# Reordering the weight loads of an attention and mixture-of-experts kernel: one expert weight ahead of the last V, half of w_in ahead of the refills

### What does this kernel compute?

```python
# attention: B=4, H=8, S=768, D=64; chunks of 32 queries, 48 context keys + 8 memory keys
a = softmax(scale * q_c @ k_full.T); out[:, :, chunk] = a @ v_full
x = out.transpose(0, 2, 1, 3).reshape(3072, 512)

# soft mixture: 8 experts, 4 slots each, w1 (8, 512, 1024), w2 (8, 1024, 512)
logits = x @ phi
slot_input = softmax(logits, axis=0).T @ x
for e in range(8):
    slot_out[e] = np.maximum(slot_input[e] @ w1[e], 0.0) @ w2[e]
x = softmax(logits, axis=1) @ slot_out

# last layer: w_in (512, 1024), w_out (1024, 512)
h = x @ w_in
solu = h * softmax(h)
return (layernorm(solu) * g_ln) @ w_out
```

### Which lines change?

SyncE's order of issue changes. Weight 6 is issued as soon as round 15 is scored, and V of round 15 after it. V and Z are laid out as v_even, z_even, v_odd, z_odd, so that the place of weight 7 holds nothing that round 15's products read; weight 7 then waits for round 14's products and weight 8 for round 15's. w_in is split into two tensors: the first half gets a place of its own behind h1z and is issued after weight 9, ahead of weights 10 to 15, once the last slot products are done; the second half keeps its turn. The amount loaded stays the same.

```diff
-        (qk, kW, vW, Z, PT), end = layout(A, [
+        (qk, kW, v_even, z_even, v_odd, z_odd, PT), end = layout(A, [
             ("qk", [P, 2, S + KW], F32), ("kW", [P, 2, NC, KEYS], F32),
-            ("vW", [P, 2, NC, D + 1], F32), ("Z", [P, 2, T, 2, KEYS], F32), ("PT", [P, T, P], F32)])
+            ("v_even", [P, NC, D + 1], F32), ("z_even", [P, T, 2, KEYS], F32),
+            ("v_odd", [P, NC, D + 1], F32), ("z_odd", [P, T, 2, KEYS], F32), ("PT", [P, T, P], F32)])
+        vW, Z = (v_even, v_odd), (z_even, z_odd)
...
-        (c4, chi, h1z), _ = layout(A + 4 * SLOT, [
+        (c4, chi, h1z), BEHIND = layout(A + 4 * SLOT, [
...
-        w_in_sb = nc.alloc_sbuf_tensor_at("w_in_sb", [P, DC, F2], F32, offset=A + 2 * SLOT)
+        (w_in0,), _ = layout(BEHIND, [("w_in0", [P, DC, F2 // 2], F32)])
+        w_in_sb = (w_in0, nc.alloc_sbuf_tensor_at("w_in1", [P, DC, F2 // 2], F32, offset=A + 2 * SLOT))
...
+            def load_w_in(n):
+                cols = slice(n * DC * 512, (n + 1) * DC * 512)
+                sp.dma_start(w_in_sb[n][:].rearrange("p c f -> p (c f)"), w_in[:, cols]).then_inc(win_in[n], 16)
...
-                if it >= 2:
+                if 2 <= it < G - 1:
                     load_v(it)
...
             sp.wait_ge(scored, G)
             load_weight(sp, RS)
+            load_v(G - 1)
+            sp.wait_ge(pv_done, G - 1)
+            load_weight(sp, RS + 1)
             sp.wait_ge(pv_done, G)
-            load_weight(sp, RS + 1)
             load_weight(sp, RS + 2)
             sp.wait_ge(slot_mm, B - 1)
             load_weight(sp, RS + 3)
+            sp.wait_ge(slot_mm, B)
+            load_w_in(0)
...
             sp.wait_ge(w_used, W_IN + 1)
-            for n in range(2):
-                cols = slice(n * 512, (n + 1) * 512)
-                sp.dma_start(w_in_sb[:, :, cols], w_in.rearrange("p (n c f) -> p n c f", n=2, c=DC)[:, n])\
-                    .then_inc(win_in[n], 16)
+            load_w_in(1)
...
-                    last = pe.matmul(psum[c * NS:(c + 1) * NS, n, :], soT[:, c, :], w_in_sb[:, c, n * 512:(n + 1) * 512],
+                    last = pe.matmul(psum[c * NS:(c + 1) * NS, n, :], soT[:, c, :], w_in_sb[n][:, c, :],
```

More of the change, by code:

```diff
@@ L113, in program @@
             ("Y2", [P, DM], F32), ("soT", [P, DC, NS], F32), ("Mpart", [P, F2], F32), ("ctile", [P, 2, P], F32R)])
-        assert top[0] <= 229344, top[0]
         slot_of = list(range(RS + 4)) + [0, 1, 2, 6, 7, 9]
         W_IN, W_OUT, W_CT = 8, 3, 4
-        w_in_sb = nc.alloc_sbuf_tensor_at("w_in_sb", [P, DC, F2], F32, offset=A + 2 * SLOT)
+        (w_in0,), _ = layout(BEHIND, [("w_in0", [P, DC, F2 // 2], F32)])
+        w_in_sb = (w_in0, nc.alloc_sbuf_tensor_at("w_in1", [P, DC, F2 // 2], F32, offset=A + 2 * SLOT))
         wraw = nc.alloc_sbuf_tensor_at("wraw", [P, FC2, DM], F32, offset=RING + W_OUT * SLOT)
@@ L128, in program @@
         assert used <= RING + W_OUT * SLOT
+        assert top[0] <= 229344, top[0]
         psum = ctx.enter_context(nc.psum_tensor("psum", [P, 8, 512], F32))
@@ L233, in load_v @@
                 wait(sp, pv_done, g - 1)
-                sp.dma_start(vW[:, g % 2].rearrange("p c d -> p (c d)"), v_dram[g]).then_inc(v_in[g % 2], 16)
+                sp.dma_start(vW[g % 2][:].rearrange("p c d -> p (c d)"), v_dram[g]).then_inc(v_in[g % 2], 16)
             def load_piece(i):
@@ L392, in _ @@
                     act.wait_ge(shifted, it + 1)
-                    act.activation(Z[:, it % 2], Z[:, it % 2], ACT.Exp, scale=float(D) ** -0.5).then_inc(exped, 1)
+                    act.activation(Z[it % 2][:], Z[it % 2][:], ACT.Exp, scale=float(D) ** -0.5).then_inc(exped, 1)
                 b = batch_at(it, 4)
@@ L481, in _ @@
                     wait(dve, p_turned, it - 1)
-                    dve.tensor_tensor(Z[:, it % 2].rearrange("q t h k -> q h t k"), s,
+                    dve.tensor_tensor(Z[it % 2][:].rearrange("q t h k -> q h t k"), s,
                                       nmax[:].unsqueeze(3).to_broadcast([P, 2, T, KEYS]), ALU.subtract)\
@@ L706, in pv @@
                             last = pe.matmul(psum[j * CHUNK:(j + 1) * CHUNK, 4 + hh, t * (D + 1):(t + 1) * (D + 1)],
-                                             PT[rows, t, j * CHUNK:(j + 1) * CHUNK], vW[rows, p, CPT * t + j, :],
+                                             PT[rows, t, j * CHUNK:(j + 1) * CHUNK], vW[p][rows, CPT * t + j, :],
                                              start=True, stop=True, skip_group_check=True)
@@ L753, in turn_p @@
                     last = pe.transpose(psum[:, 2 + t // 4, t % 4 * P:(t % 4 + 1) * P],
-                                        Z[:, p, t].rearrange("q h k -> q (h k)"), ident)
+                                        Z[p][:, t].rearrange("q h k -> q (h k)"), ident)
                 last.then_inc(p_turned, 1)
```

### What does the profiler show before the change?

One profiled execution on the slowest core, in us unless ns is written; L12 is line 12 of the kernel. 1 busy time (PEld: TensorE's weight loads), 2 busy tenths in 40 slices (PEclk: granted clock), 3 DMA queues, 4 the chain that ended last, 5 costly groups with the idle time before them and its releaser, 6 DMA issues.

```text
span 345.0 us, 11307 instructions
## 1 busy us (share of the span) xinstructions
PE 304.2 (88%) x4642; PEld 224.2 (65%) x4642; DVE 183.1 (53%) x296; ACT 156.4 (45%) x264; POOL 91.7 (27%) x229
## 2 busy tenths in 40 slices
PE   0477779878879999999877999999999999999996
PEld 0365557656656533534456888888888888888884
DVE  0357455455643475001597667656756765666540
ACT  1034326436434411400574575565566556655641
POOL 2323442343221000000031324223422332243230
PEclk9999989999999999999999999999999999999999
DMA  7889999999979999999500100100010011001001
GB/s 299 318 282 362 421 415 363 376 414 382 408 272 343 426 413 408 442 415 400 233 0 2 61 30 30 61 30 30 30 61 30 30 46 45 30 30 61 30 32 61
DMA packets 15471, 70.08 MB, mean 203 GB/s; under 512 B 1632, under 2 KB 1760, under 8 KB 14048
## 3 DMA queue, kind: packets, MB, share of 16 engines
q1 hardware_dynamic: 15456, 69.87, 51.8%
HBM read 63.58 MB, written 6.29 MB: 203 GB/s over the span
## 4 chain that ended last, share of the span: by engine, by line
PE 65%; DMA 15%; issue 6%; DVE 6%; ACT 4%; POOL 4%; POOLq 0%; SPq 0%; ACTq 0%; DVEq 0%
PE psum L936 37%; DMA qk<-in_qk_dram 10%; PE psum L952 6%; DMA w_in_sb<-in_w_in_dram 5%; PE psum L850 4%; PE psum L664 4%; PE psum L917 3%; POOL kW L321 2%; PE psum L672 2%; PE psum L753 2%; PE psum L706 2%; PE psum L887 2%; DVE Wl L598 1%; PE psum L691 1%; ACT e_sb L441 1%
## 5 line engine op out<-in xcount | busy, mean ns | idle before, releaser
L936 PE MATMUL psum<-Wh,utH 128*128 128x512 f32 x192 | 77.1, 401 | 2.7 <-DVE utL L590 2.7
L936 PE MATMUL psum<-Wl,utH 128*128 128x512 f32 x192 | 75.0, 391 | 0.0
L936 PE MATMUL psum<-Wh,utL 128*128 128x512 f32 x192 | 74.7, 389 | 0.0
L590 DVE TENSOR_TENSOR utL<-psum,utH 128x512 fp32r<-128x512 f32 x48 | 33.1, 691 | 52.5 <-ACT utH L457 52.5
L441 ACT ACTIVATE e_sb<-psum,negmax 128x1024 f32<-128x1024 f32 x24 | 26.8, 1117 | 39.2 <-DVE negmax L610 39.2
L936 PEld LDWEIGHTS psum<-Wh,utH 128*128 128x128 f32 x192 | 36.1, 188 | 10.1 <-DVE utL L590 3.6
L936 PEld LDWEIGHTS psum<-Wl,utH 128*128 128x128 f32 x192 | 36.0, 188 | 7.7
L936 PEld LDWEIGHTS psum<-Wh,utL 128*128 128x128 f32 x192 | 36.1, 188 | 6.7
L479 DVE TENSOR_REDUCE nmax<-psum 128x12 f32<-128x768 f32 x16 | 15.3, 958 | 41.4 <-PE psum L664 41.4
L664 PE MATMUL psum<-kW,qk 64*32 64x64 f32 x1536 | 20.4, 246 | 15.2 <-POOL kW L322 8.7
L355 POOL TENSOR_TENSOR st<-ssq,cst 128x1 f32<-128x1 f32 x24 | 4.9, 204 | 103.4 <-ACT junk L461 103.4
(11 more groups left out here) (118 smaller groups left out, 420.6 us busy)
## 6 DMA issues: line engine op xcount, KB each, us to landing
ring<-in_w_dram SPq DMA_DIRECT2D x32, 512.0 KB, 7.8
qk<-in_qk_dram SPq DMA_DIRECT2D x16, 784.0 KB, 7.0
vW<-in_v_dram SPq DMA_DIRECT2D x16, 780.0 KB, 6.3
slot<-in_w_dram SPq DMA_DIRECT2D x6, 2048.0 KB, 12.6
out_dram<-o_sb SPq DMA_DIRECT2D x24, 256.0 KB, 2.0
ring<-in_w_dram SPq DMA_DIRECT2D x1, 2048.0 KB, 15.2
slot<-in_w_dram SPq DMA_DIRECT2D x2, 1024.0 KB, 11.6
w_in_sb<-in_w_in_dram SPq DMA_DIRECT2D x2, 1024.0 KB, 15.4
```

What stands on the lines that cost most here:

```text
L590: dve.tensor_tensor(utL[:, pp, cs, :].rearrange("p c t -> p (c t)"), psum[:, 4 + half, :], utH[:, pp, cs, :].bitcast(F32).rearrange("p c t ...
L936: last = pe.matmul(psum[:, 6 + p, :], a[:, p, c, :], w[:, c, :], start=(c == 0 and a is utH and w is Wh), stop=(c == FC2 - 1 and w is Wl))
```

### How fast was the old version?

| | us |
|---|---|
| median of 3 runs (lowest to highest) | 346.49 (345.62 to 346.93) |
| the profiled execution's own time | 346.97 |
| its span in the profile | 345.0 |
| TensorE matmul busy | 304.2 (88%) |
| VectorE busy | 183.1 (53%) |
| ScalarE busy | 156.4 (45%) |
| the load queue, share of 16 engines' span | 51.8% |

### What was expected?

Loads share one queue, full but for one gap, yet TensorE is mostly busy near the end; only the 0.80 us wait for w_in's second half was expected to go: -0.8 us, 346.49 to 345.7 us, range 344.7 to 346.7.

### Did it help?

About level: a run takes 0.38% more time than it did.

| | before | after |
|---|---|---|
| median of 20 runs (lowest to highest), us | 346.88 (344.7 to 349.4) | 348.15 (346.0 to 350.38) |
| the profiled execution's own time, us | 346.97 | 350.38 |
| its span, us | 345.0 | 348.6 |

The ratio is 1.0038 (95% interval 1.0019 to 1.0056): slower by 1.3 us, where 0.8 us faster was forecast.

The account below looks back on a forecast made before the run.

Parts of the forecast that it names:

- when V lands: Load queue, V of round 15 behind weight 6: 3.3 MB, 8 us from 102, landing near 110, products starting at 110.30.
- The case in which V is 2.5 us later: V of round 15 lands 2.5 us after 110.30, attention tail slips as much, time 348.2 us; slower by over 0.5%: chance 0.09.
- the gap: Load queue, 102 to 106 us: 29 then 246 GB/s, 2.7 us of loading lost; weight 6 fills it, stream about 3 us ahead.
- Weight 7 follows without a new gap: Load queue after weight 6: weight 7 follows without a new gap, so the stream should run about 3 us ahead.
- The wait for the second half of w_in: TensorE before the second half of w_in, until 165.39: 0.80 us waiting for data, which goes as the half lands some 3 us sooner.
- the 2.5 us of w_in ahead of the refills: Half of w_in (1,024 KB) ahead of refills costs 2.5 us, just covered by the 3 us won; weights 14 and 15 no later.

Follow-up runs that it names:

- weight 6 ahead alone: The kernel before with one part of the change: weight 6 issued ahead of V of round 15; layout, weight 7 and w_in as before. 349.19 us against 347.03, ratio 1.0054.

### Why was the prediction wrong?

**The main cause.** V of round 15 is a load that TensorE needs soon, and the change puts a 2 MB load that it needs some 24 us later ahead of it in the one queue. In two profiled executions of the changed kernel V landed 9.6 and 10.2 us after its issue instead of 4.4, round 15's products waited 2.76 and 3.21 us for it, and that delay went through the end of attention and the expert weights, where TensorE has no slack, to the last stage. The gain of 1.0 us at the product with w_in gave part of it back. In the execution with the 2.76 us wait this is all: products +2.80, from there to w_in -0.01, w_in -1.01, together +1.8 us, the difference of the spans. That it is the main cause is shown, not argued: with V in a place of its own and issued first, and all else of the change kept, the kernel took 346.0 us against 347.03 (ratio 0.9967); with half of weight 6 ahead of V instead of all of it, 346.84 against 347.03 (0.9989); with the whole of it, 348.15 against 346.88 (1.0038) and, measured again, 348.34 against 347.26 (1.003). So in the medians the late V costs about 2.3 us: 1.3 above the kernel before with it, 1.0 below without.

**The step that failed: when V lands.** The prediction added up what stood ahead of V, 3.3 MB from 102 us (weight 6, one ring piece and V itself) at some 420 GB/s, and came to 110 us, just in time for products at 110.30. The case in which V is 2.5 us later, ending at 348.2 us, it left outside its range. V landed at 113.01 and 113.56 us. Two terms of that sum were too small.

First, the queue had more ahead of V. At 102 us the ring loads alone still had 0.83 and 0.99 MB to move, where the sum had one piece of 0.52, and in the longer of the two executions the queue moved 290 to 344 GB/s between 98 and 104 us and not 420. The trace records each of the 16 increments of V's semaphore: they come from 110.66 to 113.01 and from 110.94 to 113.56 us, on average at 111.53 and 112.03. Not one had come by 110.30, so the sum was short by 1.5 and 2.0 us before any question of a slowest engine.

Second, TensorE waits for the last of the 16, and that came another 1.5 us after the average in both. The Trainium skill has this in "DMA: Bandwidth & Descriptors", section "Why a DMA increments its semaphore by 16 and not by 1": the engines "finish independently, and the semaphore counts them". The spread of V's increments, 2.35 and 2.62 us, agrees with it. V inherits this spread: in the execution with 2.62 us the increments of weight 6, ahead of V, are spread over 2.62 us too. In the kernel before, V of round 14, ahead of the gap, has its 16 spread over 2.47 us, and V of round 15, behind the gap, over 0.51; with V issued ahead of weight 6 again in the changed kernel, and the gap back, it is 0.57. So the gap that the change filled was also the pause in which the 16 shares drew level.

The changed kernel keeps the queue at 433 GB/s while V is on its way, 1.2 of 1.99 MB being weights, so no window shows that V is late. Weight 7, moving beside V, is not what makes it late: from the last landing of the ring loads to V's landing it is 6.79 and 6.81 us with weight 7 beside it, and 6.74 and 6.78 us in two runs in which weight 7 was held back. What moves V between executions is how far the ring loads have come: with the same order of issue up to V they had 0.16 to 0.99 MB left at 102 us, and why they differ stays open.

That the median of 348.15 us lies so near the 348.2 named for a late V is partly luck: that figure was 1.7 us above a median of 346.49, and the measured time is 1.3 us above one of 346.88.

**What held.** The gap is filled: the queue moves 344 and 442 GB/s from 102 to 106 us instead of 29 and 246. Weight 7 follows without a new gap; only where weight 8 waits for the late products does the queue dip, to 262 GB/s from 116 to 118 us. With weight 7 held back until round 15's products the queue ran empty again and the time rose to 350.15 us against 347.26 (1.0103), though in the profiled execution V's wait of 2.02 us and some 1.6 us at the lower clock are the larger part of it, and the late refill 1.12 us. The wait for the second half of w_in was the price named, 0.80 us; with the half matmuls joined it gave 1.01. That the 2.5 us of w_in ahead of the refills is just covered by the filled gap held too: with V issued ahead of weight 6 again, the gap back and w_in still ahead of the refills, TensorE waited 2.46 us for refills and the kernel took 349.33 us against 347.03 (1.005).

**What was not in the sum.** The wait can have an after-effect as well: in the longest execution of the changed kernel the granted clock fell to 0.50, the 1.2 GHz level, after the wait of 3.21 us, and 1.26 us were lost on top. With both, this execution is 3.4 us longer than the profiled one before, against 1.3 in the medians; after the wait of 2.76 us the clock stayed at 1.00.

### What carries over to other kernels?

Filling a gap in a load queue is only a gain if what fills it does not stand ahead of something needed sooner; look for the first load behind the gap and ask what waits for it. Price its landing from all that is still in the queue at that moment, and from the last of the 16 shares, not from bytes over the mean rate: here the mean was 1.5 to 2.0 us later than that sum and the last share 1.5 us later still, so 0.3 us of slack was none. If the urgent load is held back by the place it goes to, give it a place of its own and issue it first.

### What did the runs show of the hardware that was not expected?

One load of 780 KB behind a full queue, with nothing behind it, moved its packets over more than 4 us, the last 2 us at 62 and 12 GB/s, though 16 engines share it. Its 16 semaphore increments lay 2.68 us apart from first to last; the same load behind a gap in the queue had them within 0.51 us.

TensorE's granted clock fell to 0.50 (1.2 GHz) after idle times of 3.21 and 2.02 us, but stayed at 1.00 after one of 2.76 us. With weight 6 ahead alone it was at 0.50 from 98 to 100 us, where the longest idle time just before was 1.29 us; the kernel before had the same 1.29 us there and stayed at 1.00. In these executions the length of the idle time alone does not tell.
